# Attention and two expert layers: reciprocals in PSUM, loads on two queues, another order at the layer boundary

## What was changed

In the fraction of both layers the Newton step writes the reciprocal over the estimate in its PSUM bank (`r`) instead of over the denominator in SBUF. In the second layer, the clamped value plus 2 goes to a buffer of its own (`ab`), and the multiplication that follows reads that buffer and the unclamped one. Half of the loads of q, k and the windows of v are issued on ScalarE's queue, and the two coefficient loads go from ScalarE's to the sync engine's. At one tile, the first of the second layer, the hidden values of the tile four ahead come before the tile's output. The 12 fillers placed between jobs (117 matmuls) go, and the one at the start shrinks from 24 to 16 matmuls. The table of positions and the staging slots of the weights (`SLOT`) are new throughout.

```diff
-FILL = [4, 4, 6, 10, 13, 10, 16, 4, 24, 11, 4, 11]
-FILL_FIRST = 24
+FILL = []
+FILL_FIRST = 16
...
-    ("dve", "leave_rest"): [159.25, 159.5, 207.5, 209.5, 270.333, 272.5, 318.5, 306.5, 354.5, 360.5],
+    ("dve", "leave_rest"): [159.6, 159.2, 210.4, 210.2, 264.5, 258.667, 342.5, 348.5, 354.5, 350.5],
...
-    ("pe", "score_local"): [6, 14, 30, 106.25, 112.333, 120.5, 130.333, 136.667],
+    ("pe", "score_local"): [6, 18, 28, 103.5, 110.5, 118.667, 125.333, 131.667],
...
-    ("sp", "load_windows"): [9, 11, 41, 45],
+    ("act", "load_k2"): [None, None, 5, 9],
+    ("act", "load_odd"): [0, 10, 112.5, 116.5],
+    ("act", "load_q2"): [None, 8],
+    ("sp", "load_coef"): [8],
+    ("sp", "load_even"): [9, 13, 42, 45],
...
             def load_k(i):
-                dma_k(sp, i, range(1 if i < 2 else 2))
+                dma_k(sp, i, range(1 if i < 4 else 2))
...
-                dma_q(sp, m, range(2 if m == 0 else 4))
+                dma_q(sp, m, range(2 if m < 2 else 4))
...
+            def load_even(n):
+                if n == 0:
+                    sp.wait_ge(guards, 9)
+                if n >= 2:
+                    wait_local_out(sp, 2 + n % 2)
+                dma_windows(sp, n, 0)
...
             for m in range(-LAG, NT):
-                if m >= 0:
-                    schedule.until(done)
-                    (output_first, output_second)[tiles[m][0]](m)
-                    done += 1
-                if m + LAG < NT:
-                    schedule.until(done)
-                    hidden(m + LAG)
-                    done += 1
+                for work, q in (((hidden, m + LAG), (output, m)) if m == N1 else ((output, m), (hidden, m + LAG))):
+                    if 0 <= q < NT:
+                        schedule.until(done)
+                        work(q)
+                        done += 1
...
+            def load_odd(n):
+                if n >= 2:
+                    wait_local_out(act, 2 + n % 2)
+                dma_windows(act, n, 1)
+
+            def load_k2(i):
+                wait_k_slot(act, i)
+                dma_k(act, i, range(1, 2))
+
+            def load_q2(m):
+                dma_q(act, m, range(2, 4))
...
                 if q >= 2:
-                    act.wait_ge(nr_done, q - 1)
+                    act.wait_ge(g_done, q - 1)
...
-                        dve.tensor_scalar(d, d, EXP_20, None, ALU.min).then_inc(clamped, 1)
+                        dve.tensor_scalar(ab[q % 2][:, 0:w], d, EXP_20, 2.0, ALU.min, ALU.add).then_inc(clamped, 1)
...
-                        dve.scalar_tensor_tensor(out=d, in0=d, scalar=2.0, in1=d, op0=ALU.add,
+                        dve.scalar_tensor_tensor(out=d, in0=d, scalar=EXP_20, in1=ab[q % 2][:, 0:w], op0=ALU.min,
                                                  op1=ALU.mult).then_inc(den_done, 1)
...
-                    dve.scalar_tensor_tensor(out=d, in0=d, scalar=(2.0, 2.0 * K2)[layer], in1=r, op0=ALU.subtract,
+                    dve.scalar_tensor_tensor(out=r, in0=d, scalar=(2.0, 2.0 * K2)[layer], in1=r, op0=ALU.subtract,
                                              op1=ALU.mult).then_inc(nr_done, 1)
...
-                        dve.scalar_tensor_tensor(out=t, in0=t, scalar=a_s[0], in1=d,
+                        dve.scalar_tensor_tensor(out=t, in0=t, scalar=a_s[0], in1=r,
                                                  op0=ALU.add, op1=ALU.mult).then_inc(g_done, 1)
...
-                        dve.tensor_tensor(t, t, d, ALU.mult).then_inc(g_done, 1)
+                        dve.tensor_tensor(t, t, r, ALU.mult).then_inc(g_done, 1)
```

More of the change, by code:

```diff
@@ L29 @@
 PLACE = {
[L30 to L48, removed]
-    ("dve", "leave_rest"): [159.25, 159.5, 207.5, 209.5, 270.333, 272.5, 318.5, 306.5, 354.5, 360.5],
-    ("dve", "max_down"): [5, 7, 17, 19, 105.333, 100.5, 120.667, 120.333, 144.5, 144.833, 161.2, 161.6, 192.333,
-        185.333, 210.6, 210.2],
@@ L52 @@
[L52 to L64, removed]
[13 rows of a table removed]
-    ("pool", "norm_down"): [3, 6, 100.333, 102.5, 106.5, 109.25, 114.5, 117.25],
-    ("pool", "norm_local"): [5, 7, 100.667, 101.6, 105.5, 109.5, 115.5, 117.5],
@@ L80 @@
[L80 to L83, removed]
[6 rows of a table removed]
-}
-SLOT = [1, 0, 5, 4, 6, 1, 11, 2, 10, 0, 5, 1, 5, 2, 0, 1, 2, 0, 1, 0, 9, 0, 2, 0, 1, 7, 8, 9, 2, 0, 1, 7]
-FILL = [4, 4, 6, 10, 13, 10, 16, 4, 24, 11, 4, 11]
@@ L96 @@
-FILL_FIRST = 24
+    ("act", "abs_coefficient"): [12],
+    ("act", "exp_down"): [15, 27, 47, 105.333, 124.25, 135.5, 139.5, 147.5],
+    ("act", "exp_local"): [11, 24, 39, 107.25, 119.5, 130.5, 140.667, 150.5],
+    ("act", "head_unit"): [36, 28, 37, 101.5, 102.625, 46, 26, 103.4, 45, 100.25, 100.5, 102.25, 103.2, 108.5,
+        103.6, 103.8, 173.5, 158.5, 172.333, 165.5, 172.667, 195.5, 157.5, 167.5, 201.5, 178.333, 162.667, 207.333,
+        162.333, 213.5, 219.5, 183.5],
+    ("act", "leave_head"): [129.75, 129.25, 154.8, 154.6, 180.5, 178.667, 207.667, 204.5, 225.667, 225.333],
@@ new lines @@
+    ("act", "load_k2"): [None, None, 5, 9],
+    ("act", "load_odd"): [0, 10, 112.5, 116.5],
+    ("act", "load_q2"): [None, 8],
+    ("act", "put_d"): [22, 23, 35, 34, 102.75, 102.875, 113.5, 111.333, 128.333, 128.667, 137.667, 137.333,
+        143.667, 145.667, 152.667, 149.5],
+    ("act", "put_down"): [25, 38, 105.667, 115.667, 129.5, 140.333, 148.667, 154.4],
+    ("act", "put_k"): [4, 3, 1, 2, 14, 13, 21, 20, 43, 102.125, 102.375, 100.75, 106.5, 125.667, 120.5, 107.5],
+    ("act", "put_p"): [18, 19, 30, 29, 107.75, 102.5, 111.667, 114.5, 125.333, 124.5, 133.5, 132.5, 143.333,
+        148.333, 154.2, 152.333],
@@ new lines @@
+    ("act", "put_q"): [6, 7, 17, 16, 33, 32, 40, 41, 44, 115.333, 124.75, 117.667, 121.5, 136.333, 145.333, 136.667],
+    ("act", "x_head"): [31, 42, 110.5, 117.333, 131.5, 142.5, 151.5, 156.5],
+    ("dve", "coefficients"): [9],
+    ("dve", "join"): [24, 29, 35, 36, 119.333, 119.667, 132.5, 132.75, 161.333, 161.667, 182.333, 182.667, 201.333,
+        201.667, 210.6, 210.8],
+    ("dve", "leave_rest"): [159.6, 159.2, 210.4, 210.2, 264.5, 258.667, 342.5, 348.5, 354.5, 350.5],
+    ("dve", "max_down"): [5, 6, 20, 19, 41, 43, 105.5, 105.25, 146.6, 146.2, 168.2, 168.6, 177.2, 177.6, 192.6,
+        192.2],
@@ new lines @@
+    ("dve", "max_local"): [3, 17, 32, 111.333, 135.5, 159.4, 179.6, 198.333],
+    ("dve", "pool_k"): [1, 0, 12, 16, 138.75, 103.667, 151.5, 139.75],
+    ("dve", "pool_q"): [2, 15, 31, 38, 138.25, 148.75, 170.5, 191.5],
+    ("dve", "rec_down"): [14, 27, 100.667, 117.5, 148.5, 169.667, 179.4, 193.667],
+    ("dve", "rec_local"): [11, 25, 40, 114.667, 139.5, 160.667, 180.667, 200.667],
+    ("dve", "rest_unit"): [33, 30, 37, 102.5, None, 45, 28, 107.5, None, 100.333, None, 103.333, 126.333, 126.667,
+        132.25, 108.333, 247.5, 222.5, 243.5, 231.5, 282.5, 294.5, 215.5, 312.5, 306.5, 258.333, 241.5, None, None,
+        330.5, None, 270.5],
@@ new lines @@
+    ("dve", "sub_down"): [7, 10, 22, 23, 42, 44, 108.667, 105.75, 146.8, 146.4, 168.4, 168.8, 177.4, 177.8, 192.8,
+        192.4],
+    ("dve", "sub_local"): [4, 18, 34, 111.667, 138.5, 159.8, 179.8, 198.667],
+    ("dve", "sum_down"): [13, 26, 46, 110.5, 148.25, 169.333, 179.2, 193.333],
+    ("dve", "sum_local"): [8, 21, 39, 114.333, 139.25, 160.333, 180.333, 200.333],
[10 rows of a table added]
+    ("pool", "norm_down"): [3, 7, 13, 101.333, 106.5, 110.5, 111.5, 114.5],
+    ("pool", "norm_local"): [2, 6, 11, 100.75, 105.5, 108.333, 112.333, 115.333],
@@ new lines @@
+    ("pool", "pool_v"): [0, 1, 4, 5, 100.25, 100.5, 103.333, 103.667],
+    ("pool", "rest_unit"): [None, None, None, None, 14, None, None, None, 10, None, 12, None, None, None, None,
+        None, None, None, None, None, None, None, None, None, None, None, None, 134.5, 119.5, None, 138.5, None],
+    ("pool", "x_rest"): [8, 9, 101.667, 104.5, 108.667, 112.667, 115.667, 117.5],
[7 rows of a table added]
+    ("dve", "head_unit"): [None, None, None, None, None, None, None, None, None, None, None, None, None, None,
+        None, None, None, None, None, None, None, None, None, None, None, None, None, None, None, None, None, None],
+}
@@ L99, in attention_moe_moe @@
+SLOT = [1, 2, 3, 2, 6, 1, 10, 2, 4, 10, 5, 1, 5, 2, 0, 1, 7, 1, 1, 0, 0, 0, 2, 9, 0, 7, 8, 0, 2, 0, 0, 7]
+FILL = []
+FILL_FIRST = 16
 def attention_moe_moe(nc, q, k, v, w_in1, w_out1, a, b, w_in2, w_out2, out):
@@ L422, in dma_k, with wait_k_slot @@
                               ).then_inc(k_loaded[i % K_SLOTS], 16)
+        def wait_k_slot(eng, i):
+            if i >= K_SLOTS:
+                for half in range(2):
+                    wait_filled(eng, ("turn_k", 2 * (i - K_SLOTS) + half, 0))
         def dma_q(eng, m, heads):
@@ L430, in dma_q, with dma_windows @@
                               ).then_inc(q_loaded[m % 2], 16)
+        def dma_windows(eng, n, par):
+            quad, T = n % 2, 4 * U
+            dst = v_win[quad].rearrange("p h t d -> p (h t) d")
```

(32 more changed lines are left out.)

## What the kernel has to compute

```python
def sm_attn(qq, kk, vv):                      # softmax attention, scale 1/8
    s = scale * np.matmul(qq, kk.transpose(0, 1, 3, 2))
    a = np.exp(s - np.max(s, axis=-1, keepdims=True))
    return np.matmul(a / (np.sum(a, axis=-1, keepdims=True) + 1e-09), vv)
# q, k, v: 2 batches x 8 heads x 576 rows x 64
out_d = sm_attn(q_d, k_d, v_d)                # rows averaged by fours
out_local = ...                               # the same on full rows, |i - j| < 4
x = np.repeat(out_d, 4, axis=2) + out_local   # -> 1152 tokens x 512
h = x @ w_in                                  # first layer, 512 -> 2048
P = a[0] + a[1] * h + a[2] * h2 + a[3] * h3
Q = 1.0 + np.abs(b[0]) * np.abs(h) + np.abs(b[1]) * h2
x = (P / (Q + 1e-06)) @ w_out                 # 2048 -> 512
h = x @ w_in2                                 # second layer
sp = np.where(h > 20.0, h, np.log1p(np.exp(np.minimum(h, 20.0))))
out = (h * np.tanh(sp)) @ w_out2
```

## Where the time went without the edit

| | |
|---|---|
| median of three runs | 490.9 us |
| the profiled execution: its own time, its span | 487.18 us, 485.4 us |
| TensorE matmul busy | 458.4 us (94%), 4621 instructions |
| VectorE busy | 387.0 us (80%), 671 |
| ScalarE busy | 302.2 us (62%), 545 |
| GpSimd busy | 152.7 us (31%), 155 |
| hardware DMA queue 1 | 46692 packets, 29.31 MB |
| hardware DMA queue 10 | 2080 packets, 0.45 MB |

### One profiled run, no edit

One profiled execution on the slowest core, in us unless ns is written; L12 is line 12 of the kernel. 1 busy time (PEld: TensorE's weight loads), 2 busy tenths in 40 slices (PEclk: granted clock), 3 DMA queues, 4 the chain that ended last, 5 costly groups with the idle time before them and its releaser, 6 DMA issues.

```text
span 485.4 us, 11599 instructions
## 1 busy us (share of the span) xinstructions
PE 458.4 (94%) x4621; PEld 337.3 (69%) x4621; DVE 387.0 (80%) x671; ACT 302.2 (62%) x545; POOL 152.7 (31%) x155
## 2 busy tenths in 40 slices
PE   6879989899999999998999996999999999999995
PEld 4667777688888888898999973444445555557662
DVE  2636779988996898689999998487788888878883
ACT  2336977677776686789988865244445555555542
POOL 6444825463053133223222221121222222221221
PEclk8875999899999999999999999899999999999999
DMA  8999977951100000063221110000000200000101
GB/s 163 151 202 314 201 202 203 147 91 16 26 1 3 1 2 3 3 194 110 61 73 45 45 46 0 1 0 1 0 1 3 86 1 0 1 2 1 66 0 45
DMA packets 48826, 30.50 MB, mean 63 GB/s; under 512 B 34180, under 2 KB 42372, under 8 KB 48772
## 3 DMA queue, kind: packets, MB, share of 16 engines
q1 hardware_dynamic: 46692, 29.31, 27.8%
q10 hardware_dynamic: 2080, 0.45, 0.5%
HBM read 27.39 MB, written 2.36 MB: 61 GB/s over the span
## 4 chain that ended last, share of the span: by engine, by line
issue 41%; PE 33%; POOL 14%; SPq 8%; DMA 2%; DVE 1%; ACT 0%; POOLq 0%; DVEq 0%; ACTq 0%
PE bank L673 13%; POOL g_all L1150 12%; PE bank L652 11%; SPq L420 2%; PE bank L622 2%; SPq L428 2%; SPq L487 1%; DMA late<-in_q 1%; PE bank L696 1%; PE bank L509 1%; SPq L472 1%; DMA raw<-in_moe_w_out 1%; SPq L469 1%; PE bank L603 1%; PE bank L551 1%
## 5 line engine op out<-in xcount | busy, mean ns | idle before, releaser
L1150 POOL TENSOR_TENSOR g_all<-work,g_all 128x512 f16<-128x512 f32 (+1 forms) x80 | 88.9, 1111 | 274.5 <-ACT g_all L848 265.3
L696 PE MATMUL bank<-late,g_all 128*128 128x512 f16 x432 | 100.9, 383 | 5.4 <-DVE x_l L998 4.0
L673 PE MATMUL bank<-g_all,w 128*128 128x256 f16 (+1 forms) x960 | 102.5, 264 | 2.3 <-POOL g_all L1150 2.2
L652 PE MATMUL bank<-x_h,w 128*128 128x256 f16 (+1 forms) x640 | 101.0, 262 | 0.0
L652 PE MATMUL bank<-x_h,late 128*128 128x512 f16 (+2 forms) x384 | 97.0, 327 | 0.0
L673 PEld LDWEIGHTS bank<-g_all,w 128*128 128x128 f16 x960 | 87.4, 98 | 12.5 <-POOL g_all L1150 4.0
L836 ACT ACTIVATE bank<-work,coef 128x512 f32<-128x512 f32 (+1 forms) x80 | 52.2, 652 | 63.6 <-DVE work L1032 62.7
L652 PE MATMUL bank<-x_l,w 128*128 128x256 f16 (+1 forms) x320 | 83.8, 262 | 0.0
L696 PEld LDWEIGHTS bank<-late,g_all 128*128 128x128 f16 x432 | 42.3, 98 | 54.2 <-DVE x_l L998 4.4
L652 PEld LDWEIGHTS bank<-x_h,w 128*128 128x128 f16 x640 | 60.9, 98 | 4.7
L652 PE MATMUL bank<-x_l,late 128*128 128x512 f16 (+2 forms) x192 | 62.8, 327 | 0.0
(11 more groups left out here) (100 smaller groups left out, 632.3 us busy)
## 6 DMA issues: line engine op xcount, KB each, us to landing
raw<-in_moe_w_out SPq DMA_DIRECT2D x12, 512.0 KB, 4.5
raw<-in_moe_w_in SPq DMA_DIRECT2D x8, 512.0 KB, 5.1
late<-in_v SPq DMA_DIRECT2D x6, 432.0 KB
late<-in_v SPq DMA_DIRECT2D x8, 288.0 KB
out<-w SPq DMA_DIRECT2D x9, 256.0 KB, 2.3
late<-in_q SPq DMA_DIRECT2D x30, 72.0 KB, 3.4
late<-in_k SPq DMA_DIRECT2D x14, 144.0 KB, 6.9
x_h<-in_moe_w_in SPq DMA_DIRECT2D x3, 512.0 KB, 8.3
```

Source lines behind the costliest of these rows:

```text
L652: last = pe.matmul(ps, w_in(l, wp)[:, kk, at], x[:, kk, t0:t0 + n], start=(kk == 0 and wp == 0 and x is x_h), stop=(kk == KD - 1 and wp == 1))
L673: last = pe.matmul(ps, w_out(0, wp)[:, f, 128 * d:128 * (d + 1)], g[q % 4][:, i * n:(i + 1) * n], start=(f == 0 and d % 2 == 0 and wp == 0 ...
L696: last = pe.matmul(y2_bank[row % 4][:, :], g[q % 4][:, i * n + 128 * t:i * n + 128 * (t + 1)], w_out(1, wp)[:, f, :], start=(f == 0 and wp ...
L1150: pool.tensor_tensor(g_l[q % 4][:, 0:w], num[q % 4][:, 0:w], g_h[q % 4][:, 0:w], ALU.subtract).then_inc(g_rest, 1)
```

## Measured

New time over old: 0.9911, so faster.

The changed kernel takes 484.17 us (median of 16 runs, 482.25 to 488.56); the kernel before, on the same chips, 488.35 us (16 runs, 487.18 to 492.12). The ratio is 0.9911, with a 95% interval of 0.9885 to 0.9937: faster by 4.2 us, about 0.9%. That is clear of the noise but small: where everything within 2% counts as the same, it is the outcome to which the prediction gave 0.17, not the "faster" with 0.70. The profiled execution of the changed kernel is its slowest of the 16, 488.56 us with a span of 486.8 us, and the one of before was the fastest of its 16, 487.18 us with 485.4 us. The two spans therefore can't be subtracted; stretches within them can be compared.

The account below looks back on a forecast made before the run. The prediction took TensorE, busy for 94% of the span, to set the pace in both layers. From 490.9 us it subtracted 6 us at the start and 3.5 us at the boundary: 481.4, say 481 us, range 470 to 492.

Parts of the forecast that it names:

- Start: First 60 us: moving half of the sync engine's load issues to ScalarE shortens the chain of issues and waits; 6 us.
- Fillers: The fillers that the change removes: they take no path time where TensorE would have waited anyway.
- Boundary: Between the layers: one hidden tile, about 2.6 us, before the 4.0 us wait, and part of 1.5 us clock loss; 3.5 us.
- VectorE: Numerator's multiplication: 1234 ns on one buffer, 679 with two; saves some 13 us over 24 tiles, counted as nothing.
- The way to be slower: First 60 us: without fillers the clock falls, ScalarE empties banks later, first layer begins 8 us later: 499 us; slower 0.13.

## Afterwards

### Why the prediction was right on the direction and too large in size

The forecast was 481 us (470 to 492), from two gains, 6 us at the start and 3.5 us at the boundary between the layers. Measured are 4.2 us in all (488.35 to 484.17 us, a ratio of 0.9911 with an interval of 0.9885 to 0.9937): faster as forecast and within the range, by less than half of the sum. The main cause is the boundary, and it gives all of it: there the kernel before waited 3.96 us for VectorE's last remainder of the first layer, and moving that one instruction earlier, alone, took the kernel before from 487.89 to 483.4 us. In every profile with one of the two pieces that act on this wait (the earlier remainder, or hidden tile before output), the time from the second layer's first hidden matmul to the end is 198.8 to 200.0 us; without them it is 204.3 us. The start gave nothing that shows. It may have taken back up to about 1 us (5.2 us won in the second layer, 4.2 us measured), but the interval of the 4.2 us, 3.1 to 5.6 us, holds both. The range was met partly by luck: it was wide enough to hold the old time too, the start was put 6 us too good and the boundary 1.7 us too poor, and the sum started from 490.9 us, where 16 runs give 488.35.

**Start: 6 us from issuing half of the loads on ScalarE's queue. This step failed.** It read the chain, mostly issues of the sync engine one after another, as time that a second queue would halve. Far less than half moved. Of the 51 loads that the sync engine issued in the first 60 us, for 58.2 us in all, ScalarE took two of k, two of q and two of the windows; in the changed kernel the sync engine still issued 49 loads there, for 57.5 us. The loads of weights all stayed, among them the issue of 4.95 us that the term counted. What did move gave no gain that can be measured: with these loads put back on one queue the changed kernel took 483.99 us, against 484.17 us with two. Nor was the length of an issue a price of its own: loads of weights, 512 KB each, took between 0.37 and 4.95 us to issue in the kernel before, and between 0.37 and 11.16 us in the changed one. That the long ones wait for the DMA engines is likely from the row in the same paragraph of the prediction, a share of 0.95 to 1.25 up to 60 us, but no run shows it by itself. The second queue brought no higher rate: 149, 184 and 222 GB/s in the first three stretches of 20 us with two queues, 158, 174 and 245 with the loads put back on one. The Trainium skill says so in "DMA: Bandwidth & Descriptors", section "Issuing engines are not separate DMA queues": transfers run on the same 16 DMA engines whichever engine issues them, and a second issuer saves only the time to issue. These rates agree.

**Fillers: no path time where TensorE would have waited anyway. Half right.** The condition doesn't hold everywhere. With the old fillers put back into the new order, the kernel took 490.88 us, 6.7 us more: in its trace 50 of them held TensorE for 7.3 us after the weights were there (24 alone for 4.3 us), and gave 2.4 us back by a higher clock. They were not put out of the old order by themselves, so what they cost or gave there is not shown.

**What the new order of the start does.** The first output of the first layer comes at 80.7 to 85.6 us in the three kernels with the new order, two queues or one, and no fillers, against 67.4 to 69.8 us in those with the old start. From there to the second layer it takes 201.3 to 202.1 us against 212.3 to 214.6. So the new order does more of the attention before the first layer and less within it; what it loses first it gets back. That this sum is near zero is measured; that the attention alone makes it is read from the order and not isolated.

**Boundary: 3.5 us. The mechanism was right, the size too small: 5.2 us.** The term counted one hidden tile (2.6 us) against the wait of 4.0 us and part of 1.5 us of slow clock, as if the remainder came when it had before. The change also moves VectorE's last remainder of the first layer from position 360.5 to 350.5, in front of a whole tile of VectorE's own work. That was in the diff and not in the sum. Alone it took the kernel before to 483.4 us (ratio 0.99, 0.9866 to 0.9933): the remainder, which in the kernel before began only at 302.21 us, is there when TensorE comes to it, and both the 3.96 us and the slow clock behind them go. The swap of hidden tile and output alone took 484.09 us (0.9909): 1.4 us of wait stay, but the granted clock from 290 to 310 us is 1.00, not 0.91. With the swap undone in the changed kernel it took 483.82 us, no more than with it. Two remedies of one wait don't add.

**VectorE: 13 us less for the numerator's multiplication, off the path. The second half held, the first failed.** The step took 1234 ns for the price of reading one buffer twice. With two buffers it takes 1236 ns. The time comes from GpSimd: in the changed kernel's timeline the subtraction for the remainder of a tile and the multiplication lie like this (start, duration):

```profile
331.86 1.16 POOL L1177 TENSOR_TENSOR g_all<-work,g_all 128x512 f16<-128x512 f32 x1 [4.02 <-ACT g_all L877]
```

```profile
331.64 0.68 DVE L1077 SCALAR_TENSOR_TENSOR work<-work,bank 128x512 f32<-128x512 f32 x1
332.23 1.32 DVE L1059 SCALAR_TENSOR_TENSOR work<-work 128x512 f32<-128x512 f32 x1
333.48 0.68 DVE L1081 SCALAR_TENSOR_TENSOR bank<-work,bank 128x512 f32<-128x512 f32 x1
```

GpSimd ends at 333.02 us, the multiplication 0.53 us later. So it is with all of them: of the 24 multiplications of this shape in the changed kernel, 23 overlap such a subtraction and end 0.53 to 0.55 us after it, and the one that overlaps none takes 0.68 us. Most of the work comes after GpSimd is done, as if VectorE stood still until then, while the operation before it, with one operand in PSUM, runs beside GpSimd in its usual 0.68 us. The second layer's last product shows the same twice, first in the kernel before, with both operands in SBUF, then with the new arithmetic alone, one operand in PSUM, each begun 0.3 us into a subtraction of 1.16 us:

```profile
296.39 1.40 DVE L1063 TENSOR_TENSOR work<-work 128x512 f32<-128x512 f32 x1
```

```profile
298.89 0.68 DVE L1063 TENSOR_TENSOR work<-work,bank 128x512 f32<-128x512 f32 x1
```

The Trainium skill, "SBUF — State Buffer", section "SBUF: two separate sides", has VectorE with two SBUF inputs and GpSimd take one port pair in turn, each for a whole instruction; these rows agree, but for the 0.15 us by which what follows GpSimd's end is shorter than a whole multiplication. The effect of the arithmetic on the time was forecast as nothing, and with the arithmetic alone the kernel took 487.52 us against 487.89 (0.9996, 0.9967 to 1.0026).

**The way to be slower** (without fillers the clock of the start falls further and the first layer begins some 8 us later, 499 us) was half met: the clock fell to 0.58 and 0.59 between 40 and 80 us, and the first output came 12 to 17 us later. But the missing fillers explain only part of that clock (with them put back it was 0.64 and 0.74 there, against 0.83 and 1.00 before), and the first output came no earlier with them (88.4 us). The step from there to a slower kernel failed, since the first layer is then shorter by nearly as much.

### What to carry to other kernels

A long issue in a chain need not be time that a second queue saves: count in the diff how many issues it really takes over, and look first at the DMA engines' share and rate in that stretch. A wait at a boundary is often one instruction standing behind unrelated work on another engine; look for where that instruction sits in its engine's own order, as moving it by one place can do what a restructured loop does, and count two remedies of the same wait once. Filler matmuls are on the path wherever the work behind them is ready before they end (7.3 us here, for 2.4 us that the clock gave back), so they have to be placed anew whenever the order around them changes.

### What the runs showed of the hardware

VectorE's multiplication of 128x512 with two SBUF operands took 0.68 us with no GpSimd subtraction beside it and up to 1.33 us with one, ending 0.53 to 0.55 us after it; with one operand moved to PSUM the last product's longest went from 1404 to 686 ns. One wait of 3.96 us cost 5.2 to 5.5 us in all, since TensorE came out of it at the lower of its two levels, 1.2 GHz (granted clock 0.91 from 290 to 310 us): the six matmuls behind it took 2.74 us, where twelve take 2.75 at full clock. After a wait of 1.4 us in the same place the granted clock of the stretch was 1.00. Moving 2.2 MB of loads from one hardware queue to the other (0.44 MB on ScalarE's queue in one kernel, 2.65 MB in the other) left the time as it was within the noise, 483.99 and 484.17 us, while the DMA engines' share stood at 0.82 to 1.21 in the first 60 us. Issuing a load of 512 KB took from 0.37 to 11.16 us within one kernel.
